# Attention and two feed-forward stages on one core: key bits with 128-row weights, reciprocals by transposes, values in two groups, one block

**Profile.** The page is one execution under the profiler, slowest core; times in us unless marked ns, Lnnn a source line. Parts: engine busy times, 40 slices in busy tenths (PEclk is TensorE's granted clock), DMA queues, the critical chain, the costliest instruction groups (busy, mean ns, idle before and its releaser), DMA issues.

```text
span 1604.8 us, 17875 instructions
## 1 busy us (share of the span) xinstructions
PE 1582.7 (99%) x7409; PEld 1279.9 (80%) x7409; DVE 461.4 (29%) x812; ACT 459.2 (29%) x750; POOL 386.7 (24%) x193
## 2 busy tenths in 40 slices
PE   8999999999999999999999999999999999999999
PEld 6776667788888878888888888888888888888887
DVE  6777775111111223221121211211112112112121
ACT  5666655544444411211121121121121112112110
POOL 4454353444444400210120040031021012004000
PEclk8999999999999999999999999999999999999999
DMA  4222220432322300110120020020011002001000
GB/s 151 65 84 80 69 73 1 158 99 92 105 92 94 104 0 1 54 52 0 32 74 0 12 94 0 1 79 27 1 53 53 0 28 77 0 7 47 27 27 27
DMA packets 26400, 81.89 MB, mean 51 GB/s; under 512 B 3152, under 2 KB 5328, under 8 KB 26320
## 3 DMA queue, kind: packets, MB, share of 16 engines
q1 hardware_dynamic: 26320, 80.76, 15.4%
HBM read 74.85 MB, written 3.15 MB: 49 GB/s over the span
## 4 chain that ended last, share of the span: by engine, by line
PE 81%; DVE 0%; ACT 0%; DMA 0%; issue 0%; DVEq 0%
PE wide_ps L543 13%; PE wide_ps L545 13%; PE wide_ps L544 13%; PE ps L768 11%; PE ps L770 11%; PE ps L769 11%; PE ps L697 3%; PE ps L698 3%; PE ps L699 3%; DMA staged<-slices 0%; DVE out_sb L970 0%; PE wide_ps L734 0%; PE wide_ps L733 0%; PE wide_ps L756 0%; ACT L886 0%; ACT w_hi_late L818 0%
## 5 line engine op out<-in xcount | busy, mean ns | idle before, releaser
L846 ACT ACTIVATE g_hi<-wide_ps 128x512 fp32r<-128x512 f32 x192 | 114.8, 598 | 870.8 <-PE wide_ps L545 870.8
L943 DVE SCALAR_TENSOR_TENSOR g_lo<-wide_ps,g_hi 128x512 fp32r<-128x512 f32 x192 | 132.8, 692 | 778.5 <-ACT g_hi L846 778.5
L656 POOL TENSOR_TENSOR w_lo_early<-staged,w_hi_early 128x1024 fp32r<-128x1024 f32 x52 | 124.4, 2392 | 773.7 <-ACT w_hi_early L818 773.7
L543 PE MATMUL wide_ps<-x_hi,w_hi_early 128*128 128x512 f32 x480 | 188.3, 392 | 3.9 <-DVE g_lo L921 3.5
L545 PE MATMUL wide_ps<-x_hi,w_lo_early 128*128 128x512 f32 x480 | 187.7, 391 | 0.0
L544 PE MATMUL wide_ps<-x_lo,w_hi_early 128*128 128x512 f32 x480 | 187.7, 391 | 0.0
L543 PE MATMUL wide_ps<-x_hi,w_hi_late 128*128 128x512 f32 x480 | 186.8, 389 | 0.0
L545 PE MATMUL wide_ps<-x_hi,w_lo_late 128*128 128x512 f32 x480 | 186.7, 389 | 0.0
L544 PE MATMUL wide_ps<-x_lo,w_hi_late 128*128 128x512 f32 x480 | 186.7, 389 | 0.0
L656 POOL TENSOR_TENSOR w_lo_late<-staged,w_hi_late 128x1024 fp32r<-128x1024 f32 x56 | 133.6, 2393 | 162.8 <-ACT w_hi_late L818 162.8
L768 PE MATMUL ps<-w_hi_late,g_hi 128*128 128x512 f32 x384 | 149.9, 390 | 0.0
(11 more groups left out here) (122 smaller groups left out, 2205.7 us busy)
## 6 DMA issues: line engine op xcount, KB each, us to landing
staged<-slices SPq DMA_DIRECT2D x108, 512.0 KB, 3.5
q_raw<-q_t SPq DMA_DIRECT2D x16, 384.0 KB, 3.1
k_raw<-k_t SPq DMA_DIRECT2D x16, 384.0 KB, 4.4
v_sb<-v_p SPq DMA_DIRECT2D x16, 192.0 KB, 2.5
out<-out_sb SPq DMA_DIRECT2D x12, 256.0 KB, 2.0
q_mask<-q_st SPq DMA_DIRECT2D x14, 192.0 KB, 2.9
w_raw<-slices SPq DMA_DIRECT2D x4, 512.0 KB, 6.4
gate_raw<-w_gate SPq DMA_DIRECT2D x1, 256.0 KB, 6.7
```

Of the source, the lines that this page charges most:

```text
L543: pe.matmul(dst, w_hi[:, cols], shared.x_hi[:, c, xs], start=(c == 0), stop=False)
L656: pool.tensor_tensor(w_lo[u % 8], staged[:, u % 4, :], as_f32(w_hi[u % 8]), ALU.subtract)\
L846: act.activation(g_hi[:, j % 4, :], hid[j % 2][:, :], ACT.Relu).then_inc(expert_hi, 1)
L943: dve.scalar_tensor_tensor(out=g_lo[:, j % 4, :], in0=hid[j % 2][:, :], scalar=0.0, in1=as_f32(g_hi[:, j % 4, :]), op0=ALU.max, op1=ALU.su ...
```

**Starting point.**

| what | value |
|---|---|
| median time | 1606.31 us |
| profiled execution, span | 1604.8 us |
| TensorE (PE) busy | 1582.7 us, 99% |
| VectorE, ScalarE, GpSimd busy | 461.4, 459.2, 386.7 us |
| the same in the stretch 100 to 200 us (attention) | PE 98.6, DVE 75.0, ACT 63.8, POOL 45.1 us |
| one clamp / right copy / key comparison / inversion on VectorE | 0.96 / 0.56 / 1.02 / 0.79 us |
| three products of the reciprocals, to the start of what follows | 0.59 us (205.07 to 205.66) |
| the first work of the second block | 283.91 us |
| granted clock, stretch 290 to 296 us; 296 to 350 us | 0.50; 1.00 |

**Reference program.**

```python
# attention: q, k, v are (2, 8, 768, 64), proj is (64, 6), all float32
q_bits = (np.einsum('bhsd,dk->bhsk', q, proj) > 0); k_bits = (... k ... > 0)
mask = q_bucket[:, :, :, None] == k_bucket[:, :, None, :]     # bucket: the 6 bits as a number
scores = np.where(mask, scale * q @ k.T, -1e9)
attn = np.exp(scores - max); attn = attn / (sum + 1e-09)
x = (attn @ v) -> (1536, 512)
# dense stage, w_in (512, 2048), w_out (2048, 512)
h = x @ w_in; g = h * np.tanh(softplus(h)); x = g @ w_out
# experts: gate (512, 8), w1 (8, 512, 1024), w2 (8, 1024, 512)
P = np.exp(x @ w_gate - max)
for _ in range(8):
    P /= P.sum(1, keepdims=True) + 1e-09
    P /= P.sum(0, keepdims=True) + 1e-09
    P *= N / E
out = sum over e of P[:, e:e + 1] * (np.maximum(x @ w1[e], 0) @ w2[e])
```

**Modification.** Key bits: the weights `pk_st[0:D]` for the low part become a tensor of their own, `pk_top`, with 128 rows, of which the lower 64 are zero, and the product reads all 128 rows of `k_mask`. Reciprocals: three products with the identity become three transposes. Values: steps 1 and 4 with three tiles of keys each in place of steps 1, 3 and 5 with two. One block holds both stages: the tensors of the feed-forward lie at fixed places over those of attention; the third hidden tile, the first mish (high part, low part), the high part of slice 4 and the load of the mish table stand inside the end of attention; the loads of slices 4 to 7 follow the last clamp.

```diff
+    pk_top = sb("pk_top", [P, 2, P], F32R)
...
+        round_high(pool, pk_top[0:D, :, :], p_raw[0:D, :, :], one[0:D, :]).then_inc(proj_ready, 1)
...
-                        parts += [(pk_st[:, j, :], k_hi[:, slot, cols]), (pk_st[0:D, j, :], k_mask[0:D, slot, cols])]
+                        parts += [(pk_st[:, j, :], k_hi[:, slot, cols]), (pk_top[:, j, :], k_mask[:, slot, cols])]
...
-                for kt in (2 * part, 2 * part + 1):
+                for kt in range(3 * part, 3 * part + 3):
...
-                if part == 2:
-                    last.then_inc(out_ready, 1)
+                if part == 1:
+                    last.then_inc(out_ready if c < CHUNKS - 1 else shared.values_done, 1)
...
-                    last = pe.matmul(out_ps[(c + 1) % 2][:, t * P:(t + 1) * P], rows, ident[:, :],
-                                     start=True, stop=True)
+                    last = pe.transpose(out_ps[(c + 1) % 2][:, t * P:(t + 1) * P], rows, ident[:, :])
...
-                if w >= 1 and i in (1, 3, 5):
-                    values(w - 1, i // 2)
+                if w >= 1 and i in (1, 4):
+                    values(w - 1, i // 3)
...
             values(CHUNKS - 1, 0)
             values(CHUNKS - 1, 1)
-            values(CHUNKS - 1, 2)
             reciprocals(CHUNKS - 1)
             pe.wait_ge(shared.slice_lo, 2)
             hidden_tile(pe, shared, shared.hid[1], 1, 0)
+            pe.wait_ge(shared.slice_lo, 3)
+            hidden_tile(pe, shared, shared.aux[0], 2, 0)
+            pe.wait_ge(normed, CHUNKS)
+            pe.wait_ge(x_lo_ready, PAIRS + 1)
...
# VectorE, start of attention
+            dve.memset(as_f32(k_mask[D:P, :, :]), 0.0).then_inc(mask_cleared, 1)
+            dve.memset(as_f32(pk_top[D:P, :, :]), 0.0).then_inc(mask_cleared, 1)
# VectorE, end of attention
             normalise(CHUNKS - 2)
+            meanwhile()
             normalise(CHUNKS - 1)
...
# ScalarE, in step(n), and behind the steps
+                if n + 3 == STEPS:
+                    act.preload_act_table_set("mish")
...
+            meanwhile()
             move_recips(CHUNKS - 1)
...
+    def first_scalar(act):
+        mish_high(act, 0, static_tile, hid[0])
+        slice_high(act, 4, static, None)
...
+    def first_vector(dve):
+        mish_low(dve, 0, static_tile, hid[0])
...
+        block = ctx.enter_context(nc.Block())
...
+        @block.tensor
+        def _(pe):
+            heads.tensor(pe)
+            layers.tensor(pe)
...
+            heads.vector(dve, lambda: layers.first_vector(dve))
+            layers.vector(dve)
```

More of the change, by code:

```diff
@@ L10 @@
+from collections import namedtuple
 from contextlib import ExitStack
@@ new lines, in attention @@
+    pq_lo = sb("pq_lo", [P, 2, P], F32R)
+    pk_st = sb("pk_st", [P, 2, P], F32R)
+    pk_top = sb("pk_top", [P, 2, P], F32R)
+    consts = sb("mask_rows", [P, 6])
+    one = sb("one", [P, 1])
+    neg_max = sb("neg_max", [P, 4])
+    row_sum = sb("row_sum", [P, 2, 3, 2])
+    sum_eps = sb("sum_eps", [P, 6])
+    inv_sum = sb("inv_sum", [P, 6])
+    inv_wide = sb("inv_wide", [P, 3, 2, D])
+    inv_sb = sb("inv_sb", [P, HS])
+    o_norm = sb("o_norm", [P, S])
+    heads_loaded = [sem("heads_loaded0"), sem("heads_loaded1")]
@@ new lines, in attention @@
+    v_loaded = [sem("v_loaded0"), sem("v_loaded1")]
+    consts_loaded = sem("consts_loaded")
+    first_loaded = [sem(f"first_loaded{i}") for i in range(4)]
+    proj_ready = sem("proj_ready")
+    mask_cleared = sem("mask_cleared")
+    head_parts = sem("head_parts")
+    q_copied = [sem(f"q_copied{i}") for i in range(4)]
+    first_highs = sem("first_highs")
+    first_lows = sem("first_lows")
+    items_ready = sem("items_ready")
+    items_used = sem("items_used")
+    q_masked = sem("q_masked")
@@ new lines, in attention, with place, score_item, bits_item @@
+    first_slices = [sem(f"first_slices{i}") for i in range(4)]
+    def place(n):
+        pair, s = divmod(n, PS)
+        return pair, s // 2, s % 2
+    def score_item(n):
+        if n < 2:
+            return 2 + n
+        pair, s = divmod(n - 2, PS)
+        return 4 + 14 * pair + s + ((s > 6) + (s > 7) if pair + 1 < PAIRS else 0)
+    def bits_item(pair, side):
+        return side if pair == 0 else 4 + 14 * (pair - 1) + (7, 9)[side]
+    def pair_scored(pair):
+        return score_item(PS * pair + PS - 1) + 1
@@ new lines, in tensor, with scores, bits, turn @@
+    def tensor(pe):
+        def scores(m):
+            pair, t, side = place(m)
+            slot, item = (2 * pair + side) % 4, score_item(m)
+            if t == 0:
+                h = 2 * pair + side
+                pe.wait_ge(head_parts, 4 * h + 4)
+                if h >= 2:
+                    pe.wait_ge(q_copied[h % 4], 16 * ((h - 2) // 4 + 1))
+                pe.wait_ge(q_masked, h + 1)
+                pe.wait_ge(k_masked, h + 1)
+            pe.wait_ge(items_used, item - 1)
+            q_cols = slice(t * P, (t + 1) * P)
+            for c in range(2):
+                k_cols = slice(c * HS, (c + 1) * HS)
+                dst = score_ps[item % 2][:, c, 0:HS]
+                pe.matmul(dst, q_st[:, slot, q_cols], k_hi[:, slot, k_cols], start=True, stop=False)
+                last = pe.matmul(dst, q_mask[:, slot, q_cols], k_mask[:, slot, k_cols], start=False, stop=True)
+            last.then_inc(items_ready, 1)
+        def bits(pair, side):
+            item = bits_item(pair, side)
+            if pair == 0:
+                pe.wait_ge(first_lows, 2 + 2 * side)
+            else:
+                pe.wait_ge(head_parts, 4 * (2 * pair + 1) + 4)
+            if item >= 2:
+                pe.wait_ge(items_used, item - 1)
+            for c in range(2):
+                cols = slice(c * HS, (c + 1) * HS)
+                parts = []
+                for j in range(2):
+                    slot = (2 * pair + j) % 4
+                    if side == 0:
+                        parts += [(pq_hi[:, j, :], q_st[:, slot, cols]), (pq_lo[:, j, :], q_st[:, slot, cols])]
+                    else:
+                        parts += [(pk_st[:, j, :], k_hi[:, slot, cols]), (pk_top[:, j, :], k_mask[:, slot, cols])]
+                for i, (w, x) in enumerate(parts):
+                    last = pe.matmul(score_ps[item % 2][:, c, 0:HS], w, x, start=(i == 0), stop=(i == 3))
+            last.then_inc(items_ready, 1)
+        def turn(n):
+            pe.wait_ge(exps_ready, n + 1)
+            for half, moved in ((0, left_moved), (1, right_moved)):
+                if n >= 1:
+                    pe.wait_ge(moved, n)
+                for kt in range(3):
+                    cols = slice((3 * half + kt) * P, (3 * half + kt + 1) * P)
+                    last = pe.transpose(turn_ps[half][:, kt * P:(kt + 1) * P], prob[:, n % 4, cols],
+                                        ident[:, :])
+                last.then_inc(turns_ready, 1)
+        def values(c, part):
+            pair = c // 2
+            if part == 0:
+                pe.wait_ge(left_moved, CS * c + CS)
+                pe.wait_ge(right_moved, CS * c + CS)
+                pe.wait_ge(v_loaded[pair % 2], 32 * (pair // 2 + 1))
+                if c >= 1:
+                    pe.wait_ge(recips_moved, c)
+            for kt in range(3 * part, 3 * part + 3):
+                for side in range(2):
+                    last = pe.matmul(out_ps[c % 2][D * side:D * side + D, 0:HS],
+                                     v_sb[:, (2 * pair + side) % 4, kt, :], p_turned[:, c % 2, side, kt, :],
+                                     start=(kt == 0), stop=(kt == QT - 1))
+            if part == 1:
+                last.then_inc(out_ready if c < CHUNKS - 1 else shared.values_done, 1)
+        def reciprocals(c):
+            pe.wait_ge(inv_spread, c + 1)
+            if c >= 1:
+                pe.wait_ge(normed, c)
+            for t in range(3):
+                rows = inv_wide[:, t, :, :].rearrange("p j d -> p (j d)")
+                last = pe.transpose(out_ps[(c + 1) % 2][:, t * P:(t + 1) * P], rows, ident[:, :])
+            last.then_inc(recips_ready, 1)
+        def step(n):
+            pair, s = divmod(n, PS)
+            w, i = divmod(n, CS)
+            if n + 2 < STEPS:
+                scores(n + 2)
+            if w >= 1 and i in (1, 4):
+                values(w - 1, i // 3)
+            turn(n)
+            if w >= 1 and i == 3:
+                reciprocals(w - 1)
+            if s == 6 and pair + 1 < PAIRS:
+                bits(pair + 1, 0)
+            if s == 7 and pair + 1 < PAIRS:
+                bits(pair + 1, 1)
+        pe.wait_ge(proj_ready, 3)
+        for _ in range(26):
+            pe.transpose(turn_ps[0][:, 0:P], ident[:, :], ident[:, :])
+        pe.wait_ge(proj_ready, 7)
+        bits(0, 0)
+        pe.wait_ge(proj_ready, 8)
+        pe.wait_ge(mask_cleared, 2)
+        bits(0, 1)
+        scores(0)
+        scores(1)
+        for n in range(STEPS):
+            step(n)
+        pe.wait_ge(x_lo_ready, PAIRS // 2)
```

(224 more changed lines are left out.)

1266 lines of the change are left out of this document (473 added, 793 removed).

**Predicted.** TensorE, busy 99% of the span, was taken to bound the kernel. Savings of 28 us, less about 17 us returning as waiting for VectorE, gave about 11 us less: 1595 us, range 1583 to 1600.

**Effect.** Run time went up by 0.81%.

The change makes the kernel slower: 1621.47 us median (1617.88 to 1621.96, 4 runs) against 1606.59 us before; ratio 1.0081, 95% interval [1.0061, 1.01]. The forecast was 1595 us, range 1583 to 1600.

A forecast was written before the change was run, and what follows sets the result against it.

The forecast's parts named there:

- Key bits: Products in attention: 128-row weights start 0.18 us before their successor, not 0.37; 64 x 0.19 = 12.2 us less.
- Reciprocals: In each of 16 chunks, six records in 0.59 us become three transposes: about 0.3 us less each, 4.7 us.
- One switch of tile shape fewer: Values in two groups save one switch in 15 chunks, at an estimated 0.3 us: 4.5 us.
- The seam: Boundary of the stages: TensorE's 3.52 us idling, a 0.4 us gap and most half clock behind go: 6.7 us.
- the waits in step 3: Second half of step 3's transposes waits for VectorE's right copy; about 17 us of the 28 us saved comes back.
- Chunks without bits: Step 3: VectorE's copy ends at 3.3 us, TensorE ready at 2.5; about 0.8 us lost in eight chunks, 6.5 us.
- Chunks with bits: Key comparison and two masks come before step 3's copy: 1.6 us lost in each of seven chunks, 11 us.
- The clock: Strongest slower way: 1.6 us loop waits drop the clock, 2.8 us more each, seven times 20 us: 1615 us.

**Why the prediction was wrong.**

The prediction added up 28 us of savings, took off 17 us of new waits for VectorE in step 3, and came to 1595 us. The measured time is 1621.47 us.

**The main cause.** Grouping the values in steps 1 and 4 leaves step 3 without work that hides VectorE. With the values back in three groups and the rest of the change kept, the kernel took 1591.53 us; so the regrouping costs 29.9 us (27.5 us by the ratios to the kernel before), and without it the change is faster than the kernel before. Made alone in the kernel before, it gave 1636.48 us. It is not the number of groups: two groups in steps 1 and 3 gave 1589.32 us.

**The savings were right in kind and mostly in size.** Key bits: products with 128-row weights start 0.17 us apart against 0.37 us, about as forecast, 12 us of TensorE's work; yet they shortened the kernel by only about 5 us over the same kernel without them (1591.53 against 1597.21 us, by the ratios 0.31%), and the waits for the right copy rose from 8.1 to 13.4 us. Reciprocals: 4.7 us forecast, about 3.9 us measured, known to some 3 us (ratio 0.9965 with the block alone, 0.9941 with the reciprocals too). One switch of tile shape fewer: forecast at an estimated 0.3 us, for which no row was given, 4.5 us in all; the timelines give 0.32 us a chunk, 4.8 us (worked out below). The seam: 6.7 us forecast; with only the block changed the kernel took 1601.06 us, 5.6 us less by the ratio. In the changed kernel the part from the first hidden tile to the end went from 1331.8 to 1324.3 us, and the idle time of 3.52 us is gone.

**The step that failed: the waits in step 3 and the clock behind them.** The place and the order of VectorE's operations were forecast as they came; three sizes were not.

*Chunks without bits.* The forecast took the inversion at 0.79 us, the figure of a chunk that nothing disturbed, and so 0.8 us of waiting in each of eight chunks, 6.5 us. There the waits were 2.97, 2.95, 2.96, 1.84, 1.68, 2.94 and 0.31 us, 15.7 us. The reason is GpSimd: while it splits a head, VectorE's add on six numbers takes 1.37 us instead of 0.17 and the spreading copy 1.80 instead of 0.36, the add ending with GpSimd's operation to 0.03 us and the copy 0.2 us behind it. When GpSimd was made to wait for the inversion, with no other change, they took 0.16 and 0.36 us and the wait of 2.96 us became 0.31 us (so 0.8 us was too much for an undisturbed chunk). When VectorE was freed of both operations (one reciprocal of six numbers, the copy on ScalarE), the waits for VectorE fell from 27.3 to 11.2 us and the kernel from 1621.47 to 1604.8 us. The trace before showed it in six of sixteen chunks (0.79 + 0.19 + 1.47 us against 0.17 + 0.19 + 0.36 us); the forecast read one chunk with bits, where GpSimd was idle during the inversion, and took it for all.

The Trainium skill, SBUF — State Buffer, section "Who interferes with whom", says that VectorE in a mode with two ports and GpSimd share a pair of ports as an exclusive lock, and that a copy and a tensor_scalar without accumulator output can use it. The traces agree: the add, the mask products and the copy between SBUF tiles are the ones stretched, while the clamp, which reads PSUM and writes its accumulator, takes 0.94 to 0.96 us in all its 96 instances, and the reciprocal of six numbers 0.19 us.

*Chunks with bits.* The forecast said 1.6 us for each, all for VectorE, with the two key masks at 1.16 us. Measured were 1.48 to 1.49 us in five of seven (1.11 us in the first, 3.12 us in the last), 11.7 us in all against 11. That agreement is luck. In six of the seven chunks the masks took 2.27 us or more, beside GpSimd's operation; and in these TensorE came to the wait 0.8 us late, since it had waited that long for ScalarE's left copy, behind a rounding of 0.84 us and two query masks of 1.76 us. Where neither was so, in the first chunk, the wait was 1.11 us. The waits for ScalarE are 5.4 us in all; the forecast had none. With both kinds of masks moved to two later steps the kernel took 1613.16 us, 8.3 us less (6.3 us by the ratios).

*The clock.* A granted clock that falls behind waits of 1.6 us was named as the way to the slower side, but the sum had nothing for it, and it is a large part of the outcome. In the loop of attention (from 28 us on) there are six stretches at the lower level, 0.50, where the kernel before had one. Added up in steps of 1 us, the clock lost there is worth 15.4 us of full clock against 1.7 us, an estimate from the profile. Three of the stretches stand behind waits of 2.94 to 2.97 us, one behind the wait of 3.12 us, and two behind the 0.79 and 1.49 us of a chunk with bits. After the wait of 2.97 us the mean clock was 0.54 for 6.6 us; with transposes of the identity in that wait it was 1.00, and the kernel with six such fills took 1616.33 us, about 4 to 5 us less, with more work. Not each wait does it: behind the equal wait of 2.96 us that ended at 134.31 us the clock stayed at 1.00, as it did behind 0.80 and 1.49 us in three chunks with bits. What decides is open.

Set against the forecast, the waits for VectorE came out 9.8 us longer (27.3 against 17.5), those for ScalarE 5.4 us, and the low clock in the loop 13.7 us: 29 us, where the time missed by 26.5 us. Against that, 6.1 us of such waits stood in the kernel before already, which the forecast did not set off; some 3 us of the miss stay open. A small part of the low clock lies in the waits themselves and costs nothing.

**The sum for the regrouping.** TensorE's waits for the two copies are 32.7 us against 13.8 us with three groups, 18.9 us more. The mean clock of the profiled execution is 0.987 against 0.997, which over the spans is 21.1 us of full clock lost (0.013 x 1619.8) against 4.8 us, 16.3 us more. The switches of tile shape give back about 4.8 us: per chunk three groups take 3 x (1.45 + 0.15) us and two 2 x (2.09 + 0.15) us, 0.32 us less, in 15 chunks. Here 1.45 and 2.09 us are the distances from the start of a group to the start of what follows, and 0.15 us is what the products just before and behind a group take longer than elsewhere. Together 30.4 us; the two profiled executions differ by 31.2 us (1619.8 - 1588.6).

**What to carry to other kernels.**

Before work of the critical engine is moved out of a step, ask what it hides there: read each operation of the engine that this step waits for in every phase (minimum, median and maximum, not one instance), since one with a median of 0.17 us can take 1.4 us where another engine runs beside it. An operation that looked undisturbed can be stretched once a shortening elsewhere moves it under the other engine's work, as the key masks did (1.16 to 2.27 us). A wait on TensorE is paid twice when the granted clock falls behind it. Where the number of groups is to be cut, try which steps they stand in: the same two groups gave 1621 us in steps 1 and 4 and 1589 us in steps 1 and 3.

**What the runs showed of the hardware.**

- VectorE's reciprocal costs by the element: 0.19 us for 128x6 and 2.55 us for 128x384, about 6.2 ns for each further element of a partition (an estimate, (2.55 - 0.19) / 378), where the spreading copy writes 384 in 0.36 us. The Trainium skill, VectorE: DVE Perf Modes, section "Walkthrough: the 8-slice pipeline in each mode", says that the reciprocal is an iterative division with a repeat count of eight. The measured cost of an element agrees in kind.
- VectorE's add on 128x6 took 0.17 us alone and up to 1.70 us beside GpSimd in the changed kernel; a copy of 128x384 between SBUF tiles 0.36 and 1.81 us; two mask products on 64x768 1.16 and 2.27 us.
- Products that alternate between 64-row and 128-row weights start 0.37 us apart, with 128 rows throughout 0.17 us, at 384 columns. The Trainium skill, TensorEngine Tiling (Array Packing), section "Key Properties", says that changing the tiling mode drains TensorE. No run here looks inside such a switch. At this alternation the half-empty weights are dearer than zeros in the other half.
- A wait of 2.97 us that ended at 58.9 us was followed by a clock of 0.50, one of 2.96 us that ended at 134.3 us by 1.00.
